# Attention and two feed-forward layers on one core: a rebuilt opening for the first two units, and VectorE's low half of the gate moved within every slot

## The chip, the cores and the metric

The kernel runs on one core of a Trainium2 chip. The metric is the device time of one execution in microseconds (us), median over runs. The five engines are named as in the profile: PE (TensorE, with PEld its weight loads), DVE (VectorE), ACT (ScalarE), POOL (GpSimd) and SP (SyncE, which here only issues DMAs); ACTq and SPq are DMA issues on the queues of ACT and SP.

## What is computed

```python
for t in range(S):                       # 4 batches, 8 heads, S = 768, head size 48
    state = alpha[:, :, t, :, None] * state + einsum('bhd,bhe->bhde', k[:, :, t], v[:, :, t])
    y[:, :, t] = einsum('bhd,bhde->bhe', q[:, :, t], state)
x = y.transpose(0, 2, 1, 3).reshape(3072, 384)
h = x @ w_in                             # 384 -> 2048
x = where(h >= 1, h, where(h <= -1, 0, (h + 1) ** 2 / 4)) @ w_out
h = x @ w_in2
out = (h * clip(h + 3, 0, 6) / 6) @ w_out2
```

## The kernel before

The 3072 tokens are cut into 8 units of 384 (half a sequence each). Every matrix product of the feed-forward layers is made of three fp32r matmuls from a high and a low half of each factor (`three`, L480). A layer and unit take 16 **slots** of 128 hidden columns. In slot s PE runs `up` of slot s + 2, the attention work put there, then `down` of slot s (L526 to L534). For each slot ACT computes the two activations of the gate, DVE the `join` (L786), ACT the high half (`g_high`, L631) and DVE the low half (`g_low`, L792); `down` of that slot and `up` two slots later wait for it.

Attention of a unit has two stages. In the **rows** stage the 12 rows of every block of 12 tokens are multiplied with each other: DVE multiplies (L682) and reduces (L686) row by row, POOL multiplies decays into keys and queries (`decay_keys`, `run_decays`, `decay_queries`, `over_second`, `over_third`), DVE forms key ends (`block_ends`, `key_ends`). SP then writes queries, keys, key ends and the reduced sums to HBM (`write_q`, `write_k`, `write_e`, `write_S`, L231 to L260), the sums in eight DMAs of runs of 48 bytes. In the **pairs** stage four pairs of heads are read back token by token (`load_tm`, `load_kS`, `load_S`, `load_v`). PE transposes a pair (`to_dims`, L375), DVE scales it (`levels`, L710), PE makes state additions and scores (`products`, L446) together with the outputs of the pair before, DVE runs the states over eight chunks (`states`, L726) and selects the scores (`keep`, L746), ACT copies the outputs into the feed-forward input (`values`, `x_high`), POOL takes its low half (`input_chunk`).

The order is written out by hand. `slots()` (L160) starts two units early: in u = -2 unit 0 has its rows, in u = -1 unit 0 has its pairs and unit 1 its rows; feed-forward begins with u = 0, and in it unit u + 1 has its pairs (in slots 0, 3, 6, 9 the transposes, in 1, 4, 7, 10 the products) and unit u + 2 its rows (`block_slots`, L46). On DVE a slot is `join`, attention and rows, `g_low` (L839 to L850). The weights of the first layer come in eight groups through three staging buffers: loaded by ACT and SP, high halves by ACT, low halves by DVE (`W_SPLIT`, L194). There is one home each for raw queries, keys, decays and products (L108 to L112, `prod` also holds the key ends), and one set of PSUM banks for the pairs.

Of the kernel before, what the change touches and what calls it, by code (L numbers as in the profile page):

```python
# [5 lines left out]
F32 = mybir.dt.float32  # L6
# [6 lines left out]
P = 128  # L13
# [16 lines left out]
STAGES = 3  # L30
# [15 lines left out]
def block_slots(u):  # L46

    first = 0 if u != -1 else 1
    return {first: (0, 1), 2: (2,), 3 if u != -1 else 4: (3,), 5: (4, 5, 6, 7), 6: (8,), 8: (9,), 9: (10, 11)}


def gated_attention_ffn(nc, q, k, v, alpha, w_in1, w_out1, w_in2, w_out2, out):
# [6 lines left out]
    with ctx:  # L59
# [3 lines left out]
        def sem(name):  # L63
# [6 lines left out]
        add_ps, score_ps = q_ps, k_ps  # L70

        wa_hi, wa_lo = sb("wa_hi", [P, FS, DM], F32R), sb("wa_lo", [P, FS, DM], F32R)
# [6 lines left out]
        prod = sb("prod", [P, 2, ROWS, D])  # L79
        sS = sb("sS", [P, GROUPS * (SUB * ROWS + SUB)])  # L80
# [25 lines left out]


        bq = x_mid[:, 5].rearrange("p c t -> p (c t)").rearrange("p (h r d) -> p h r d", h=2, r=ROWS)  # L108
        bk = x_mid[:, 6].rearrange("p c t -> p (c t)").rearrange("p (h r d) -> p h r d", h=2, r=ROWS)
        x_in = x_mid[:, 7]  # L110
        staged = x_mid[:, 0:5].rearrange("p u c t -> p (u c t)")
        ring = [ba[:, :, :, :].rearrange("p h r d -> p (h r d)")[:, j * DM:(j + 1) * DM] for j in range(3)] + \  # L112
               [prod[:, :, :, :].rearrange("p h r d -> p (h r d)")[:, j * DM:(j + 1) * DM] for j in range(3)]
# [6 lines left out]
        bq6, bk6, ba6, prod6 = groups(bq), groups(bk), groups(ba[:, :, :, :]), groups(prod[:, :, :, :])  # L120
        sS6 = sS[:, :].rearrange("p (g x) -> p g x", g=GROUPS)
        sSh = sS[:, :].rearrange("p (h x) -> p h x", h=2)

# [6 lines left out]
        s_rq, s_rk, s_ra = sem("s_rq"), sem("s_rk"), sem("s_ra")  # L130
        s_prod, s_red = sem("s_prod"), sem("s_red")
        s_kh, s_cum, s_qt, s_dd = sem("s_kh"), sem("s_cum"), sem("s_qt"), sem("s_dd")
# [5 lines left out]
        s_v = [sem("s_v0"), sem("s_v1")]  # L138
        s_T, s_DTp = sem("s_T"), sem("s_DTp")
# [6 lines left out]
        s_wraw = [sem(f"s_wraw{j}") for j in range(STAGES)]  # L146
# [10 lines left out]
        def unit_ok(a):  # L157
            return 0 <= a < UNITS

        def slots():  # L160

            return [(u, s) for u in range(-2, UNITS) for s in range(FS)]

        def staged_group(j):

            return staged[:, (j % STAGES) * FGROUP * DM:(j % STAGES + 1) * FGROUP * DM]

        def group_parts(j):

            f0 = (j // 2) * FGROUP  # L170
            hi, lo = ((wa_hi, wa_lo), (wb_hi, wb_lo))[j % 2]
            hi, lo, src = hi[:, f0:f0 + FGROUP, :], lo[:, f0:f0 + FGROUP, :], staged_group(j)
            if j % 2 == 0:
                src = src.rearrange("p (c f n) -> p f c n", c=KM, f=FGROUP)
                hi = hi.rearrange("p f (c n) -> p f c n", c=KM)
                lo = lo.rearrange("p f (c n) -> p f c n", c=KM)
            else:
                src = src.rearrange("p (f n) -> p f n", f=FGROUP)
            return hi, lo, src

        def swap_parts(j):

            f = j // 2
            hi, lo = ((wa_hi, wa_lo), (wb_hi, wb_lo))[j % 2]
            return hi[:, f, :], lo[:, f, :], ring[j % WRING]

        STAGED_BYTES = [64 if j % 2 == 0 else 16 for j in range(WGROUPS)]

        def staged_count(j):

            return sum(STAGED_BYTES[i] for i in range(j + 1) if i % STAGES == j % STAGES)


        W_SPLIT = {(-2, 11): 0, (-2, 12): 1, (-2, 13): 2, (-1, 13): 3, (-1, 14): 4, (0, 5): 5, (0, 8): 6, (0, 11): 7}  # L194
# [8 lines left out]
        def load_w(eng, j):  # L203
            f0, signal = (j // 2) * FGROUP, s_wraw[j % STAGES]
            if j >= STAGES:
                eng.wait_ge(s_w, j - STAGES + 1)
            if j % 2 == 0:
                dst = staged_group(j).rearrange("p (c n) -> p c n", c=KM)
                cols = slice(f0 * P, (f0 + FGROUP) * P)
                for r0, r1, first, step in ((0, 48, 0, 96), (48, 64, 288, 32), (64, 112, 48, 96), (112, 128, 304, 32)):  # L210
                    eng.dma_start(dst[r0:r1], rows_of(w_in1[:, cols], first, step, r1 - r0)).then_inc(signal, 16)
            else:
                eng.dma_start(staged_group(j).rearrange("p (f n) -> p f n", f=FGROUP),
                              w_out1[f0 * P:(f0 + FGROUP) * P, :].rearrange("(f p) n -> p f n", p=P)).then_inc(signal, 16)
# [8 lines left out]

        @block.sync
        def _(sp):
            def write_rows(t, dram, signal):
                for h in range(2):
                    sp.dma_start(dram[h].rearrange("p (b r) d -> (p b) (r d)", r=ROWS),
                                 t[:, h].rearrange("p r d -> p (r d)")).then_inc(signal, 16)

            def write_q(b):  # L231
                sp.wait_ge(s_qt, 3 * (b + 1))
                if b:
                    sp.wait_ge(s_tm, 64 * PAIRS * b)
                write_rows(bq, d_q, s_qo)

            def write_k(b):
                sp.wait_ge(s_kh, 5 * (b + 1))
                write_rows(bk, d_k, s_ko)

            def write_e(b):
                sp.wait_ge(s_kend, b + 1)
                if b:
                    sp.wait_ge(s_kS, 32 * PAIRS * b)
                for h in range(2):
                    sp.dma_start(d_e[h].rearrange("p (b r) d -> (p b) (r d)", r=ROWS),
                                 prod[:, h].rearrange("p r d -> p (r d)")).then_inc(s_eo, 16)

            def write_S(b):
                sp.wait_ge(s_red, ROWS * (b + 1))  # L250
                if b:
                    sp.wait_ge(s_S[0], 32 * b)
                    sp.wait_ge(s_S[1], 32 * b)
                else:
                    sp.wait_ge(s_dzero, 16 * PAIRS)
                for h, (t0, t1) in enumerate(TROWS):
                    for i in range(4):
                        dst = d_p[t0 + i * ROWS:t0 + (i + 1) * ROWS].rearrange("j p c i -> (p c) j i")
                        src = sSh[i:P:4, h, 0:ROWS * ROWS].rearrange("p (j i) -> p j i", j=ROWS)
                        sp.dma_start(dst[:, :, i * ROWS:(i + 1) * ROWS], src).then_inc(s_So, 16)  # L260

            def load_tm(n):
                a, p = n // PAIRS, ORDER[n % PAIRS]
                if n % PAIRS == 0:
                    sp.wait_ge(s_qo, 32 * (a + 1))
                    sp.wait_ge(s_ko, 32 * (a + 1))
                if n:
                    sp.wait_ge(s_T, 2 * n)
                for t, dram in ((0, d_q), (1, d_k)):
                    for h in range(2):  # L270
                        sp.dma_start(tm[0:TOK, t, :, h, 0:D], dram[h, p].rearrange("(t k) d -> k t d", k=TOK)).then_inc(
                            s_tm, 16)
# [758 lines left out]
```

## Time and profile before

| | us |
|---|---|
| runs | 1075.63, 1075.97, 1078.85 (median 1075.97) |
| profiled execution, its own time | 1073.86 |
| span of the profile | 1072.1 |
| PE busy | 950.6 (89%) |
| DVE busy | 608.0 (57%) |
| ACT busy | 419.0 (39%) |
| POOL busy | 247.0 (23%) |

The profile comes from one execution; its own time is 1.8 us above its span. Busy shares are means over stages with different limits, so the stages are read apart: the opening until the first activation of the first layer, eight units of that layer, eight of the second.

### The profile page before, as it was taken

To read this page: it belongs to the slowest core of one execution; us is meant where nothing else is said; L and a number is where in the kernel's file an instruction comes from. 1 tells how busy PE (TensorE), PEld (TensorE's weight loads), DVE (VectorE), ACT (ScalarE), POOL (GpSimd) and SP (SyncE) were. 2 spreads that over 40 slices of the span, in tenths; PEclk is the share of its full clock that TensorE was granted. 3 is DMA by queue.
4 is the path that set the end of the run, shared out by engine and by line. 5 is a ranking of instruction groups with operands and counts; after the bars stand their busy time and mean duration, and the time that the engine had idled before them with its cause. 6 is when DMAs were issued, how large, how long until landed. Compare 5 with 4: busy or idle time off the path is not lost.

```text
span 1072.1 us, 24088 instructions
## 1 busy us (share of the span) xinstructions
PE 950.6 (89%) x9864; PEld 926.6 (86%) x9864; DVE 608.0 (57%) x1223; ACT 419.0 (39%) x801; POOL 247.0 (23%) x296
## 2 busy tenths in 40 slices
PE   0025788999999999999999999999999999999998
PEld 0024687989989989899899999999999999999998
DVE  5638568687685895868855466533433343434343
ACT  1101434535444454454454554333333333333332
POOL 5233532242322432324220143210101010101000
PEclk9999899999999999999999999999999999999999
DMA  8573761824527338354252224000000000000000
GB/s 191 139 139 59 170 116 35 187 56 118 106 57 162 60 82 156 60 133 88 48 125 58 58 67 125 1 1 24 23 1 23 1 23 1 23 1 23 1 23 23
DMA packets 164910, 74.62 MB, mean 70 GB/s; under 512 B 132864, under 2 KB 150976, under 8 KB 164800
## 3 DMA queue, kind: packets, MB, share of 16 engines
q1 hardware_dynamic: 154576, 57.15, 23.9%
q10 hardware_dynamic: 10224, 15.93, 6.6%
q8 instruction: 78, 1.28, 0.5%
q14 instruction: 32, 0.26, 0.1%
HBM read 51.12 MB, written 20.74 MB: 67 GB/s over the span
## 4 chain that ended last, share of the span: by engine, by line
PE 57%; DVE 3%; issue 1%; ACT 1%; ACTq 0%; DVEq 0%
PE acc_ps L481 9%; PE h_ps L481 9%; PE h_ps L483 9%; PE acc_ps L483 9%; PE h_ps L482 9%; PE acc_ps L482 9%; PE at_ps L442 1%; DVE prod L682 1%; PE at_ps L400 1%; PE at_ps L431 1%; DVE sS L686 1%; PE at_ps L412 0%; ACT g L623 0%; PE at_ps L383 0%; ACT g L626 0%
## 5 line engine op out<-in xcount | busy, mean ns | idle before, releaser
L790 DVE SCALAR_TENSOR_TENSOR h_ps<-g,h_ps 128x384 f32<-128x384 f32 x256 | 143.5, 560 | 274.5 <-ACT g L628 169.1
L543 ACT ACTIVATE g_hi<-h_ps 128x384 fp32r<-128x384 f32 x256 | 125.5, 490 | 133.5 <-DVE h_ps L790 133.0
L481 PE MATMUL h_ps<-x_hi,wa_hi 128*128 128x384 f32 x384 | 132.2, 344 | 20.3 <-DVE g_lo L796 20.2
L628 ACT ACTIVATE g<-h_ps,half_bias 128x384 f32<-128x384 f32 x128 | 74.5, 582 | 179.6 <-PE h_ps L483 179.6
L481 PE MATMUL acc_ps<-g_hi,wb_hi 128*128 128x384 f32 x384 | 136.0, 354 | 1.0 <-DVE x_mid L819 1.0
L623 ACT ACTIVATE g<-h_ps,half_bias 128x384 f32<-128x384 f32 x128 | 74.3, 581 | 148.5 <-PE h_ps L483 135.4
L483 PE MATMUL h_ps<-x_hi,wa_lo 128*128 128x384 f32 x384 | 130.4, 340 | 0.0
L482 PE MATMUL h_ps<-x_lo,wa_hi 128*128 128x384 f32 x384 | 130.3, 339 | 0.0
L483 PE MATMUL acc_ps<-g_hi,wb_lo 128*128 128x384 f32 x384 | 129.5, 337 | 0.8 <-issue 0.8
L482 PE MATMUL acc_ps<-g_lo,wb_hi 128*128 128x384 f32 x384 | 129.1, 336 | 0.0
L481 PE MATMUL acc_ps<-wa_hi,g_hi 128*128 128x384 f32 x384 | 128.7, 335 | 0.0
L481 PE MATMUL h_ps<-x_hi,wb_hi 128*128 128x384 f32 x384 | 128.3, 334 | 0.1
L483 PE MATMUL h_ps<-x_hi,wb_lo 128*128 128x384 f32 x384 | 128.3, 334 | 0.0
L482 PE MATMUL acc_ps<-wa_lo,g_hi 128*128 128x384 f32 x384 | 128.3, 334 | 0.0
L483 PE MATMUL acc_ps<-wa_hi,g_lo 128*128 128x384 f32 x384 | 128.3, 334 | 0.0
L482 PE MATMUL h_ps<-x_lo,wb_hi 128*128 128x384 f32 x384 | 128.3, 334 | 0.0
L798 DVE SCALAR_TENSOR_TENSOR g_lo<-h_ps,g_hi 128x384 fp32r<-128x384 f32 x128 | 71.4, 558 | 71.3 <-ACT g_hi L543 71.3
L481 PEld LDWEIGHTS h_ps<-x_hi,wa_hi 128*128 128x128 f32 x384 | 73.5, 192 | 25.6 <-DVE g_lo L796 14.7
L796 DVE TENSOR_TENSOR g_lo<-h_ps,g_hi 128x384 fp32r<-128x384 f32 x128 | 70.6, 551 | 42.0 <-ACT g_hi L543 41.9
L682 DVE TENSOR_TENSOR prod<-x_mid 128x384 f32<-128x384 f32 (+3 forms) x96 | 80.7, 841 | 19.1 <-POOL x_mid L874 8.8
L686 DVE TENSOR_REDUCE sS<-prod 128x8 f32<-128x384 f32 (+3 forms) x96 | 77.2, 804 | 4.4 <-DMA d_p<-sS 1.1
L383 PE MATMUL at_ps<-ident,tm 96*112 96x96 f32 x256 | 29.9, 265 | 55.2 <-DMA tm<-d_k 51.3
(105 smaller groups left out, 1705.8 us busy)
## 6 DMA issues: line engine op xcount, KB each, us to landing
pT<-d_p SPq DMA_DIRECT2D x32, 168.0 KB, 2.8
x_mid<-in_q ACTq DMA_DIRECT2D x32, 144.0 KB, 4.5
d_q<-x_mid SPq DMA_DIRECT2D x16, 288.0 KB, 2.5
d_k<-x_mid SPq DMA_DIRECT2D x16, 288.0 KB, 3.6
d_e<-prod SPq DMA_DIRECT2D x16, 288.0 KB, 3.3
tm<-d_q SPq DMA_DIRECT2D x64, 72.0 KB, 2.6
tm<-d_k SPq DMA_DIRECT2D x64, 72.0 KB, 2.6
kS<-d_e SPq DMA_DIRECT2D x64, 72.0 KB, 3.1
```

The costliest lines, as they stand in the source:

```text
L383: last = nc.tensor.transpose(dst[0:R, i * TOK:(i + 1) * TOK], src, ident[0:TOK, 0:TOK])
L481: nc.tensor.matmul(out_ap, hi_l, hi_r, start=start, stop=False, skip_group_check=True)
L482: nc.tensor.matmul(out_ap, hi_l, lo_r, start=False, stop=False, skip_group_check=True)
L483: return nc.tensor.matmul(out_ap, lo_l, hi_r, start=False, stop=stop, skip_group_check=True)
L543: return nc.scalar.activation(dst, src, ACT.Copy, **kw)
L623: nc.scalar.activation(g[:, s % 2, :], h_ps[:, s % 2, 0:U], ACT.Relu, bias=half_bias[:, 0:1], scale=0.5).then_inc(s_relu, 1)
L628: nc.scalar.activation(g[:, s % 2, :], h_ps[:, s % 2, 0:U], ACT.Relu, bias=half_bias[:, 1:2], scale=1.0).then_inc(s_sq, 1)
L682: nc.vector.tensor_tensor(of, keys, each, ALU.mult).then_inc(s_prod, 1)
L686: nc.vector.reduce_sum(sums, of, axis=AX.X).then_inc(s_red, 1)
L790: nc.vector.scalar_tensor_tensor(full, g[:, s % 2, :], ops[0], full, ops[1], ops[2]).then_inc(s_g, 1)
L796: ins = nc.vector.tensor_tensor(g_lo[:, s % 3, :], h_ps[:, s % 2, 0:U], high, ALU.subtract)
L798: ins = nc.vector.scalar_tensor_tensor(g_lo[:, s % 3, :], h_ps[:, s % 2, 0:U], 1.0 / 6.0, high, ALU.mult, ALU.subtract)
```

## The change

**Opening.** The rows of unit 0 run back to back on DVE, which also takes its key decays (`first_keys`), a third of its query decays and the second keys; POOL takes the key ends (`first_ends`). The pairs of unit 0 have buffers, value tiles and semaphores of their own (`tm_of`, `kS_of`, `vv_of`, `pT_of`), and pairs 1 and 3 their own PSUM banks, borrowed from the feed-forward layers (`banks`). SP and ACT share their DMAs, the sums among them. The raw rows of unit 1 have a home of their own (`home`) and are loaded at the start; its rows 0 to 3 lie among unit 0's pairs. Key ends no longer go to `prod`; third keys, third queries and key ends go to a new tile `spare`.

**First units.** Unit 1's rows 4 to 11 lie in slots 0 to 5 of the first unit of the first layer, its pairs in slots 5 to 13 (`pair_slots`), unit 2's rows in slots 6 to 14. Unit 2's pairs and unit 3's rows start one and two slots into the next unit; from unit 4's rows on the places are as before, but for key ends two slots earlier. The waits of SP and the raw loads on ACT follow.

**Weights.** Two staging buffers instead of three; all groups are loaded on ACT's queue (`W_LOAD`); low halves of groups 0 and 1 on DVE, of 2 to 7 on POOL. `wa_hi`, `wa_lo` are laid out with 2048 columns a chunk, so that in the second layer a moving operand is three runs of 128.

**Every slot.** DVE does `join`, `levels` (`far`), `g_low`, and then states, keeps and rows.

```diff
+    at = {0: [(1, 4), (1, 5)], 1: [(1, 6), (1, 7)], 2: [(1, "ends"), (1, 8)], 3: [(1, 9), (1, "keys")], 4: [(1, 10)],
+          5: [(1, 11)], 6: [(2, 0), (2, 1)], 7: [(2, 2)], 8: [(2, 3)], 9: [(2, 4), (2, 5)], 10: [(2, 6), (2, 7)],
+          11: [(2, "ends"), (2, 8)], 12: [(2, 9)], 13: [(2, "keys"), (2, 10)], 14: [(2, 11)]}
...
+    at = {2: [(2, "a")], 3: [(2, "k")], 4: [(2, "q")], 14: [(3, "a")], 15: [(3, "q")], 16: [(3, "k")]}
...
+    if a == 1:
+        return (5, 7, 9, 11), (6, 8, 10, 12), 13
+    if a == 2:
+        return (17, 20, 23, 26), (18, 21, 24, 27), 28
...
+        W_LOAD = {1: 4, 3: 5, 5: 6, 7: 7}
+        W_HIGH = {0: 3, 3: 4, 5: 5, 7: 6, 9: 7}
+        W_LOW = {1: 3, 4: 4, 6: 5, 8: 6, 10: 7}
...
+            def blocks_out(b):
+                n = PAIRS * b
+                write_k(b)
+                write_q(b)
+                write_e(b)
+                load_tm(n)
+                load_kS(n)
+                write_S(b)
+                load_v(n)
+                load_S(n)
+                load_v(n + 1)
+                load_S(n + 1)
...
+                if what == "q":
+                    if b == 2:
+                        act.wait_ge(s_eo, 32 * b)
...
+            act.wait_ge(s_eo, 32)
+            keys_in(act, 0, first_kS[0])
+            act.wait_ge(s_qo, outs(0))
+            act.wait_ge(s_ko, outs(0))
+            rows_in(act, 1, first_tm[1])
+            keys_in(act, 1, first_kS[1])
+            act.wait_ge(s_red, ROWS)
+            act.wait_ge(s_dzero, 16 * PAIRS)
+            sums_out(act, 1)
+            dims(0)
...
                 if i == 0 and b:
                     dve.wait_ge(s_So, 128 * b)
                 nc.vector.reduce_sum(sums, of, axis=AX.X).then_inc(s_red, 1)
...
-            for u, s in slots():
...
-                if u >= 0:
-                    join(u * FS + s + LAG)
-                attention(u, s)
...
-                if u >= 0:
-                    g_low(u * FS + s + LAG)
...
+            row(1, 0)
+            w_low(0)
+            levels(0)
+            w_low(1)
+            states(0)
+            levels(1)
+            row(1, 1)
+            keep(0)
...
+            levels(3)
+            first_low(0)
+            row(1, 3)
+            states(3)
+            keep(3)
...
+            for s in range(L2):
+                join(s + LAG)
+                far(s)
+                g_low(s + LAG)
+                attention(s)
```

How instructions move, at three places (in DVE's names `x_mid`, `ba` and `spare` are homes of raw rows and weights, `q` and `kd` scaled queries and keys, `sS` the sums, `St` the states).

DVE in the opening, before: from the last row of unit 0 to the scores of its first pair.

```order
L708 TENSOR_TENSOR prod<-x_mid,ebl 128x1152
L763 TENSOR_TENSOR wa_lo<-x_mid,wa_hi 128x1536
L763 TENSOR_TENSOR wb_lo<-x_mid,wb_hi 128x1536
...
L718 TENSOR_TENSOR kd<-at_ps,G 112x192
L723 TENSOR_TENSOR q<-at_ps,Q 112x192
L741 COPY St<-at_ps 112x48
L743 SCALAR_TENSOR_TENSOR St<-St,Ct,at_ps 112x48 x6
```

The same place in the change.

```order
L904 TENSOR_TENSOR prod<-x_mid 128x6x48
L908 TENSOR_REDUCE sS<-prod 128x6
L1020 TENSOR_TENSOR wa_lo<-spare,wa_hi 128x3x512
L975 TENSOR_TENSOR kd<-at_ps,G 112x192
L980 TENSOR_TENSOR q<-at_ps,Q 112x192
L1020 TENSOR_TENSOR wb_lo<-x_mid,wb_hi 128x1536
L998 COPY St<-at_ps 112x48
```

Unit 1's row 0 now stands ahead of the first levels of unit 0 (`kd`, `q`), and its reduction waits for unit 0's sums in HBM; the key ends are gone from here.

SP in the change, from unit 1's key ends to its second pair's values.

```order
L341 DMA d_e<-x_mid 128x576 x2
L356 DMA tm<-d_q 96x4x48 x2
L356 DMA tm<-d_k 96x4x48 x2
L363 DMA kS<-d_e 48x8x48 x2
L349 DMA d_p<-sS 32x12x12 x8
L370 DMA vv<-in_v 48x8x48 x2
```

The order within these is that of before; the place is new, since it now lies in slots 3 to 6 of the first feed-forward unit.

DVE in slot 9 of a later unit, before.

```order
L790 SCALAR_TENSOR_TENSOR h_ps<-g,h_ps 128x384
L718 TENSOR_TENSOR kd<-at_ps,G 112x192
L723 TENSOR_TENSOR q<-at_ps,Q 112x192
L682 TENSOR_TENSOR prod<-x_mid 128x2x384
L686 TENSOR_REDUCE sS<-prod 128x2x8
...
L796 TENSOR_TENSOR g_lo<-h_ps,g_hi 128x384
```

A slot of the same kind in the change.

```order
L1052 SCALAR_TENSOR_TENSOR h_ps<-g,h_ps 128x384
L975 TENSOR_TENSOR kd<-at_ps,G 112x192
L980 TENSOR_TENSOR q<-at_ps,Q 112x192
L1058 TENSOR_TENSOR g_lo<-h_ps,g_hi 128x384
L904 TENSOR_TENSOR prod<-x_mid 128x2x384
```

The low half has moved from behind the rows to ahead of them.

## Rows read from the trace of the kernel before

**Rows 1.** Timeline of ACT: activation of unit starts (start us, us, instruction [idle <-releaser]).

```profile
121.30 0.56 ACT L623 ACTIVATE g<-h_ps,half_bias 128x384 f32<-128x384 f32 x1
...
203.95 0.58 ACT L623 ACTIVATE g<-h_ps,half_bias 128x384 f32<-128x384 f32 x1 [2.22 <-issue]
...
274.24 0.58 ACT L623 ACTIVATE g<-h_ps,half_bias 128x384 f32<-128x384 f32 x1 [1.56 <-issue]
...
551.12 0.58 ACT L623 ACTIVATE g<-h_ps,half_bias 128x384 f32<-128x384 f32 x1 [0.98 <-PE h_ps L483]
...
616.78 0.58 ACT L623 ACTIVATE g<-h_ps,half_bias 128x384 f32<-128x384 f32 x1 [0.86 <-PE h_ps L483]
...
667.32 0.58 ACT L628 ACTIVATE g<-h_ps,half_bias 128x384 f32<-128x384 f32 x1 [0.86 <-PE h_ps L483]
```

**Rows 2.** Timeline of PE, DVE and ACT, pairs of unit 0, in order of time.

```profile
55.80 1.53 PE L383 MATMUL at_ps<-ident,tm 96*112 96x96 f32 x8 [31.65 <-DMA tm<-d_k]
...
94.68 1.52 PE L400 MATMUL at_ps<-vv,kS 48*48 48x48 f32 x32 [8.07 <-DVE q L723]
...
97.89 1.52 PE L442 MATMUL at_ps<-pT,vv 48*48 48x48 f32 x32
...
99.00 0.17 DVE L741 COPY St<-at_ps 112x48 f32<-112x48 f32 x1
...
99.45 0.99 ACT L543 ACTIVATE x_mid<-at_ps 48x384 f32<-48x384 f32 x2 [4.66 <-PE at_ps L442]
...
101.57 0.38 DVE L758 COPY_PREDICATED pT<-mask,at_ps 112x192 f32<-112x192 uint32 x1
...
104.11 0.35 DVE L723 TENSOR_TENSOR q<-at_ps,Q 112x192 f32<-112x192 f32 x1
...
111.07 1.36 PE L431 MATMUL at_ps<-q,St 48*48 48x48 f32 x28 [1.72 <-POOL q L937]
```

**Rows 3.** Page, costliest groups: busy us, mean ns | idle before, releaser.

```profile
L481 PE MATMUL h_ps<-x_hi,wa_hi 128*128 128x384 f32 x384 | 132.2, 344 | 20.3 <-DVE g_lo L796 20.2
```

**Rows 4.** Timeline of DVE, unit 0's rows: row 4, row 8, end of row 11.

```profile
22.69 0.63 DVE L682 TENSOR_TENSOR prod<-x_mid 128x384 f32<-128x384 f32 x1 [2.17 <-POOL x_mid L885]
...
28.17 1.73 DVE L682 TENSOR_TENSOR prod<-x_mid 128x768 f32<-128x768 f32 x1 [0.52 <-POOL x_mid L902]
...
37.03 0.95 DVE L686 TENSOR_REDUCE sS<-prod 128x16 f32<-128x768 f32 x1
```

**Rows 5.** DMA view: issues, KB each, median us from issue to landing.

```profile
d_e<-prod SPq DMA_DIRECT2D x16, 288.0 KB, 3.3
...
tm<-d_k SPq DMA_DIRECT2D x64, 72.0 KB, 2.6
...
vv<-in_v SPq DMA_DIRECT2D x60, 72.0 KB, 2.8
...
x_mid<-in_moe_w_in ACTq DMA_DIRECT2D x4, 288.0 KB, 10.6
d_p<-sS SPq DMA_DIRECT2D x64, 18.0 KB, 4.6
```

**Rows 6.** Timeline of ACT's queue: raw decays of a later unit issued.

```profile
332.57 2.19 ACTq L222 DMA_DIRECT2D ba<-in_alpha  x4
```

**Rows 7.** Timeline of SP's queue: the sums of units 0 and 1 issued.

```profile
50.61 7.37 SPq L260 DMA_DIRECT2D d_p<-sS  x8
...
121.39 7.21 SPq L260 DMA_DIRECT2D d_p<-sS  x8
```

**Rows 8.** Timeline of DVE: a low half that waits for nothing but ACT.

```profile
276.53 0.56 DVE L796 TENSOR_TENSOR g_lo<-h_ps,g_hi 128x384 fp32r<-128x384 f32 x1 [0.56 <-ACT g_hi L543]
```

**Rows 9.** Groups of POOL's instructions by form: busy us, mean ns | idle.

```profile
L885 POOL TENSOR_TENSOR x_mid<-x_mid,ba 128x1152 f32<-128x1152 f32 x8 | 21.1, 2634 | 14.9 <-DVE prod L682 14.8
```

**Rows 10.** Groups of PE's instructions by form: far scores, near scores.

```profile
L412 PE MATMUL at_ps<-q,kd 48*36 48x24 f32 x1024 | 25.0, 195 | 0.0
L407 PE MATMUL at_ps<-qT,kT 48*36 48x24 f32 x1024 | 24.7, 194 | 0.0
```

More of the change, by code:

```diff
@@ L29 @@
 WRING = 6
-STAGES = 3
 FGROUP = 4
@@ L450, in products @@
                 pe.wait_ge(s_kd, n + 1)
+                k = n % PAIRS
                 if k:
@@ new lines, in _ @@
+            keys_in(act, 3, first_kS[3])
+            dims(1)
+            load_w(act, 2)
+            load_w(act, 3)
+            pair_out(0)
+            dims(2)
+            dims(3)
+            pair_out(1)
+            pair_out(2)
+            w_high(2)
+            pair_out(3)
+            for i in range(LAG):
+                gate(i)
+                g_high(i)
+            for s in range(L2):
+                gate(s + LAG)
+                attention(s)
+                g_high(s + LAG)
+                if s in W_HIGH:
+                    w_high(W_HIGH[s])
+                if s in W_LOAD:
+                    load_w(act, W_LOAD[s])
+                for b, what in RAW_AT.get(s, ()):
+                    load_raw(b, what)
@@ L768, in swap_low, with far, attention @@
                 nc.vector.tensor_tensor(lo, src, hi.bitcast(F32), ALU.subtract).then_inc(s_w2, 1)
[L770 to L781 removed]
+            def far(s):
+                if s in A_AT:
+                    levels(A_AT[s])
+            def attention(s):
+                if s in B_AT:
+                    states(B_AT[s])
+                    keep(B_AT[s])
+                for b, what in ROWS_AT.get(s, ()):
+                    if what == "ends":
                         block_ends(b)
[L783 removed]
+                    elif what == "keys":
                         key_ends(b)
+                    else:
+                        row(b, what)
             def join(s):
@@ L1004, in _ @@
             pool.wait_ge(s_const, 1)
-            for u, s in slots():
-                slot(u, s)
+            for i in range(1, SUB):
+                run_decays(0, i)
+            decay_queries(0)
+            whole_blocks(0)
+            third_queries(0)
+            second_queries(0)
+            third_keys(0)
+            first_ends()
+            tables(0)
+            behind(1, 0)
+            from_chunk(0)
+            behind(1, 1)
+            from_chunk(1)
+            behind(1, 2)
+            from_chunk(2)
+            behind(1, 3)
+            from_chunk(3)
+            w_low(2)
+            for s in range(L2):
+                slot(s)
             swap_high(2 * FS - 1)
```

859 lines of the change are left out of this document (532 added, 327 removed).

## The prediction

> **What bounds the kernel now.** I read the starts of the units first [rows 1]: the first activation of the first layer stands at 121.30, unit 0 takes 82.65 (to 203.95), unit 1 70.29 (to 274.24), units 2 to 5 together 276.88 (to 551.12), unit 6 65.66, and unit 7, which has no attention beside it, 50.54, or 3.16 a slot. The second layer keeps that pace. Unit 6 has pairs beside it but no rows, and its activations wait for PE alone: 65.66 is what a unit with pairs costs when PE is the bound. So units 1 to 5 stand 18.9 above that floor, unit 0 17.0, and the opening, in which PE has little to do, is 121.3. Next the opening [rows 2]: PE's first transposes wait until 55.80 for the pair's way through HBM, and four pairs follow one behind the other until 116. Last the page's largest wait of PE for DVE [rows 3]: `up` waits 20.2 in all for the low half L796, most of it in units 0 to 5. That is all that moving it can give back to PE directly.
>
> **The rows of unit 0.** DVE took 15.3 from row 4 at 22.69 to the end of row 11 at 37.98 [rows 4]. The release of row 4, 2.17 of waiting for a POOL operation on 1152 elements, becomes a DVE operation on 384: row 4 starts at about 20.5. One more operation of 0.6 comes in (second keys). POOL now works beside these rows with some 10 us of two-input operations (estimate: a dozen, 2.6 for 1152 elements [rows 9] and less for fewer) that used to run in DVE's gaps. A product of 768 elements took 1.73 beside such a POOL operation, where the sum of the same size took 0.95 [rows 4]; I charge five such waits, 3.6. Row 11 ends at 20.5 + 15.3 + 0.6 + 3.6 = 40.
>
> **To the first levels.** Unit 1's row 0 is queued on DVE ahead of them and waits for unit 0's sums in HBM. ACT issues half of these behind eight other DMAs, the first of which wait for the written key ends. POOL ends those at about 36 (estimate: third keys follow second keys at 28, then two products beside DVE); issue 1.2, landing 3.3 [rows 5], eight DMAs at 2.19 / 4 each [rows 6], 4.4, four of the sums at 7.37 / 8 each [rows 7], 3.7, landing 4.6 [rows 5]: 53.2, less up to 1 where the other queue is empty. The reduction and one low half of the weights (about 2, twice a 768 operation) follow: first levels at 54.5. Bounds: 49 with landings at 3 and no waiting beside POOL, 60 with each landing 2 longer.
>
> **The four pairs.** PE's blocks: products with the outputs of the pair before, from 94.68 to 99.41, 4.7 [rows 2], three times; the first products without them 3.2 (94.68 to 97.89); two pairs of transposes that nothing covers, 1.5 each; the last outputs 1.4 + 1.5: 23.2. Ahead of each products DVE's two levels (0.35 each) and ACT's copy, 1.2, four times: 4.8. Behind the fourth products PE waits 4.4 more: DVE's row 3 (2.8 for its 1152 elements, by the 0.95 for 768 [rows 4]) and then states and keep (99.00 to 101.95, 2.95), with POOL's query decays ahead of its last product. At the end values 0.99, high half 0.5, low half 0.6, the last three matmuls of the first `up` 1.0 (344 ns each [rows 3]): 3.1. Sum 35.5, so the first activation comes at 90 instead of 121.3: **-31.3**.
>
> **Unit 0 of the feed-forward.** This gives much back. A slot in which DVE is the bound costs join 0.56, the wait for ACT's high half 0.56, low half 0.56 [rows 8], so 1.7, plus its rows. From the first activation: first low half at 3.0 and second at 5.9; slots 0 to 3 have 2.5, 2.5, 3.2 and 3.4 of rows, ends and key ends (a row is two operations of 0.6 or of 0.95 [rows 4], ends and key ends 1.2 and 1.4 by their size), 24.3 in all; ACT's loads in slots 1 to 3 (2.2 each, [rows 6]) and its wait for POOL, which has a low half of 1536 elements (3.5 by [rows 9]) ahead of unit 1's second keys, I put at 4.5: key ends done at 28.8. They are written (1), SP loads the pair (2) and it lands (2.6 to 4.5, the queues carry weights): PE's transposes in slot 5 at 36, where PE could have been at 22 (six slots of 3.16 behind 3.0). ACT's queue holds raw queries that wait for the same key ends to land (3.3, then 2.2 to issue), so the activation of that slot starts at 36 as well. Join, levels, low half, row 11: 42. Only then SP issues the sums, 7.2 [rows 7], and behind them the values of the pair, 1.1, landing 2.8: products in slot 6 at 53. The ten slots from there cost the floor, 65.66 - 6 x 3.16 = 46.7, less a part of slot 6 that is done: 45. Unit 0 takes 98: **+15.3**. Bounds: 85 if half the waits of 36 and 53 are covered, 107 if loads land at the slow values.
>
> **Units 1 to 7.** DVE frees PE from waits for the low half, but in each slot now sits idle for ACT's 0.56 [rows 8], which rows filled before; with some eleven busy slots a unit that is up to 6 more for DVE. Key ends two slots earlier let SP write earlier, off the raw loads. I take -1.5 for each of units 2 to 5, **-6**; bounds -14.2 (all at the floor) and +6. Unit 1: its first values come late by some 3 again, which eats its share: 0.
>
> **Costs at nothing.** The second layer's moving operand in runs of 128: near scores read theirs in runs of 12, far scores in one, 194 against 195 [rows 10]. Key ends as two operations, four more write DMAs a unit: DVE gains a fixed part of 0.1, SP is idle half of a unit; if SP were not, 2.2 us a unit by [rows 6]. Low halves on POOL: priced above only where something queues behind them.
>
> **Sum.** 1073.86 - 31.3 + 15.3 - 6 = 1051.9. The median shown is 2.1 above that execution, less than my error. I predict **1052**.
>
> **Rivals.**
> *The floor is reached.* Unit 0's transfers are covered as far as 85 (+2.4) and units 1 to 5 come to the floor within 2 each (-9): 1073.9 - 31.3 + 2.4 - 9 = 1036. For it speaks that [rows 3] names the very wait that goes; against it the idle 0.56 of DVE in every slot. Chance 0.18.
> *POOL holds DVE, or the round trips are slow.* Six low halves of 1536 on POOL, 3.5 each, 21 us, stand against DVE's products as the operation in [rows 4] did; if 12 of it reaches PE beyond what is charged, or the first levels come at 60 with later round trips as slow: 1064. The Trainium skill (GPSIMD Engine Reference, Specifications) says that the SBUF interfaces of GpSimd are shared with VectorE and that they contend with a VectorE instruction that has two SBUF inputs. By that rule all of the 21 would count, less the 4.5 charged, an estimate of 1068; the 1.73 in the row agrees with the rule, but most of DVE's work in a slot reads PSUM. Chance 0.16.
> *The weights stop ACT: slower.* Groups 4 to 7 are loaded in slots 1, 3, 5, 7 on ACT's own queue, and converted two slots later by the same engine, which stands still until they land. In the crowded opening they took 10.6 [rows 5]; two slots are 8 to 9. From a landing of 13 on each group stops the gate by over 4, and the four together stretch unit 0 past 116, which eats the whole gain: at 14 unit 0 is 118, 1078. Against it: less is in flight by then. Chance 0.07.
> *The opening is not shortened*: if unit 1's rows among the pairs hold the pairs to the old pace, the activation comes at 105, 16.3 earlier, unit 0 gives back its 15.3 and later units nothing: 1072.9, no change. Four pairs that had PE's banks to themselves took 60, so this speaks for it; that pairs 1 and 3 have banks of their own speaks against. Chance 0.04.
>
> **How the numbers follow.** Forecast (1040 to 1060) 0.55, floor 0.18, POOL or round trips 0.16, opening at the old pace 0.04, slower 0.07. The range reaches from 1028 (opening 5 better, unit 0 at 85, units near the floor) to 1068 (opening 5 worse, unit 0 at 107, nothing from later units). About 0.3%, 3 us, can be told from no change. Faster: 0.55 + 0.18 + 0.16 + 0.01 of the fourth, 0.90; same 0.03, the fourth's rest; slower 0.07. The range leaves out the last two cases.
>
> **What would show it.** First activation of the first layer near 90, its levels near 54 behind a reduction that waits for the sums; a gap of PE in slot 5 ended by the pair's transposes and a longer one in slot 6 ended by values that land behind eight DMAs of sums; unit 0 near 98, units 2 to 5 near 67.7, the second layer at 3.12 to 3.16 a slot. Wrong if unit 0 stays under 85 or exceeds 107, if later units come to 66, or if ACT waits for weights in slots 3 to 9.

## The result, and the profile after

The changed kernel takes 1099.51 us (median of 4 runs, 1097.45 to 1101.73) beside 1075.8 of the kernel before on the same chip: 1.0224 times as long, 95% interval [1.0201, 1.0246]. It is slower, and outside the range. The profiled execution took 1101.73 with a span of 1099.9, mean granted clock of TensorE 0.966 (before: 1072.1, 0.993).

The first view to read is again the starts of the units, ACT's activations in the timeline of the changed kernel (start, duration, instruction, [idle before <-releaser]); they answer to [rows 1]:

```profile
86.36 0.58 ACT L810 ACTIVATE g<-h_ps,half_bias 128x384 f32<-128x384 f32 x1 [2.01 <-PE h_ps L649]
...
196.00 0.58 ACT L810 ACTIVATE g<-h_ps,half_bias 128x384 f32<-128x384 f32 x1 [2.89 <-PE h_ps L649]
...
278.17 0.58 ACT L810 ACTIVATE g<-h_ps,half_bias 128x384 f32<-128x384 f32 x1 [1.59 <-PE h_ps L649]
...
578.08 0.58 ACT L810 ACTIVATE g<-h_ps,half_bias 128x384 f32<-128x384 f32 x1 [0.97 <-PE h_ps L649]
...
644.49 0.58 ACT L810 ACTIVATE g<-h_ps,half_bias 128x384 f32<-128x384 f32 x1 [0.86 <-PE h_ps L649]
```

Differences of such starts give this table (us, each from one profiled execution). The kernels after the second column are the experiments below.

| | before | changed | undo_low | rows_17 | row_4 | before_row4 |
|---|---|---|---|---|---|---|
| first activation | 121.30 | 86.36 | 84.93 | 85.87 | 86.48 | 121.36 |
| unit 0 | 82.65 | 109.64 | 100.01 | 101.25 | 99.79 | 80.75 |
| unit 1 | 70.29 | 82.17 | 81.75 | 73.51 | 73.77 | 68.64 |
| units 2 to 5 | 276.88 | 299.91 | 287.23 | 285.22 | 276.52 | 273.06 |
| unit 6 | 65.66 | 66.41 | 65.64 | 66.02 | 66.19 | 66.48 |
| unit 7 | 50.54 | 50.57 | 50.57 | 50.56 | 50.57 | 50.55 |
| median of the runs | 1075.8 | 1099.5 | 1077.6 | 1068.5 | 1059.8 | 1067.7 |

So the opening gave 34.9, unit 0 took 27.0 of it back, unit 1 11.9, units 2 to 5 23.0 and unit 6 0.8; the second layer kept its pace. -34.9 + 62.7 is the 27.8 between the spans.

Two groups of the page of the changed kernel show what the moved low half did (instructions | busy us, mean ns | idle before, what ended it); the first answers to [rows 3]:

```profile
L647 PE MATMUL h_ps<-x_hi,wa_hi 128*128 128x384 f32 x384 | 134.7, 351 | 13.3 <-DVE g_lo L1058 13.3
...
L1058 DVE TENSOR_TENSOR g_lo<-h_ps,g_hi 128x384 fp32r<-128x384 f32 x128 | 71.4, 558 | 93.8 <-ACT g_hi L719 93.8
```

PE's wait for the low half fell from 20.2 to 13.3, as the edit intends. DVE's own wait ahead of it, for ACT's high half, more than doubled: 93.8, where the same group before has 42.0. The waits of units 2 to 5 alone show the exchange (who waited on whom: us in all, times, longest), the kernel before first, then the changed one:

```profile
PE h_ps L481 <- DVE g_lo L796: 8.5, 9, 1.7
DVE h_ps L790 <- ACT g L626: 46.5, 32, 3.5
DVE g_lo L796 <- ACT g_hi L543: 15.7, 20, 2.3
...
PE at_ps L563 <- DVE q L980: 12.3, 9, 2.6
PE h_ps L647 <- DVE g_lo L1058: 4.1, 5, 1.5
DVE g_lo L1058 <- ACT g_hi L719: 41.5, 64, 1.4
DVE h_ps L1052 <- ACT g L813: 31.3, 19, 4.2
```

DVE now waits for ACT's high half in every one of the 64 slots, 25.8 more in all; 15.2 of that came off its wait ahead of the join, so some 11 of DVE's idle time are new. What stands behind the low half on DVE came later. PE's wait for the low half fell by 4.4 there, and a wait of 12.3 for the levels (`q`), which the kernel before does not have in these units, came in its place. Unit 4 shows one of these. Timeline of the changed kernel, DVE from the join of slot 5 to the levels of slot 6, then PE:

```profile
461.52 0.56 DVE L1052 SCALAR_TENSOR_TENSOR h_ps<-g,h_ps 128x384 f32<-128x384 f32 x1
462.64 0.56 DVE L1058 TENSOR_TENSOR g_lo<-h_ps,g_hi 128x384 fp32r<-128x384 f32 x1 [0.56 <-ACT g_hi L719]
463.11 0.55 DVE L904 TENSOR_TENSOR prod<-x_mid 128x384 f32<-128x384 f32 x1
...
467.92 0.55 DVE L1052 SCALAR_TENSOR_TENSOR h_ps<-g,h_ps 128x384 f32<-128x384 f32 x1
468.38 0.35 DVE L975 TENSOR_TENSOR kd<-at_ps,G 112x192 f32<-112x192 f32 x1
468.65 0.35 DVE L980 TENSOR_TENSOR q<-at_ps,Q 112x192 f32<-112x192 f32 x1
...
469.14 0.80 PE L563 MATMUL at_ps<-vv,kS 48*48 48x48 f32 x27 [2.13 <-DVE q L980]
...
472.59 1.11 PE L608 MATMUL at_ps<-pT,vv 48*48 48x48 f32 x21 [1.07 <-issue]
```

From join to levels are 6.86: the low half with its empty 0.56 ahead, then four rows. PE has its low half early and runs on, but then stands 2.13 for the levels of slot 6, and 1.07 a little later for something the trace doesn't name. The stretches of the same place (us, busy us of PE, PEld, DVE, ACT, POOL with counts; granted clock of TensorE, where 1.00 is 2.4 GHz; DMA share; GB/s) show what followed:

```profile
467.00:469.10 2.10, 0.01 (x1) 0.00 (x0) 1.96 (x5) 0.34 (x1) 1.53 (x2) 1.00 0.03 6
469.10:471.00 1.90, 1.86 (x128) 1.89 (x130) 1.30 (x3) 1.53 (x4) 1.90 (x2) 1.00 0.04 10
471.00:473.60 2.60, 1.53 (x38) 1.31 (x32) 2.53 (x5) 0.00 (x0) 2.10 (x3) 0.52 0.31 59
473.60:476.00 2.40, 2.40 (x10) 2.36 (x8) 2.18 (x3) 1.64 (x4) 0.58 (x1) 0.50 0.40 98
476.00:478.00 2.00, 2.00 (x8) 2.00 (x8) 1.52 (x5) 0.34 (x1) 0.43 (x1) 0.52 0.88 261
478.00:480.00 2.00, 2.00 (x13) 2.00 (x12) 1.45 (x6) 0.95 (x2) 0.00 (x0) 1.00 0.87 299
```

The clock goes from 2.4 to 1.2 GHz for 7 us: eight matmuls in 2 us where full speed does 13. Over units 2 to 5 the granted clock is 1.00 in the kernel before and 0.97 in the changed one.

### The profile page after: what moved, and what is told of

The parts are those of the page before. It is cut to its first block, busy times and chain, and to the rows that moved or that the text cites. A ratio compares the mean times of both kernels' runs of the same rounds, so it can differ in the third digit from the quotient of the medians.

```text
span 1099.9 us, 24199 instructions
## 1 busy us (share of the span) xinstructions
PE 974.5 (89%) x9864; PEld 949.3 (86%) x9864; DVE 629.5 (57%) x1231; ACT 417.4 (38%) x801; POOL 260.8 (24%) x312
## 4 chain that ended last, share of the span: by engine, by line
PE 49%; DVE 3%; issue 1%; ACT 1%; POOL 0%; DVEq 0%; ACTq 0%; POOLq 0%
PE acc_ps L647 8%; PE acc_ps L648 8%; PE acc_ps L649 8%; PE h_ps L647 8%; PE h_ps L648 8%; PE h_ps L649 8%; DVE prod L904 1%; DVE h_ps L1052 1%; ACT g_hi L719 1%; PE at_ps L608 0%; DVE sS L908 0%; DVE St L1000 0%; PE at_ps L563 0%; PE at_ps L597 0%; PE at_ps L546 0%
## 5 line engine op out<-in xcount | busy, mean ns | idle before, releaser
L647 PE MATMUL acc_ps<-g_hi,wb_hi 128*128 128x384 f32 x384 | 141.8, 369 | 5.5 <-DVE x_mid L1093 2.8
L647 PE MATMUL h_ps<-x_hi,wa_hi 128*128 128x384 f32 x384 | 134.7, 351 | 13.3 <-DVE g_lo L1058 13.3
L649 PE MATMUL acc_ps<-g_hi,wb_lo 128*128 128x384 f32 x384 | 134.5, 350 | 0.4 <-issue 0.4
L648 PE MATMUL acc_ps<-g_lo,wb_hi 128*128 128x384 f32 x384 | 134.6, 350 | 0.0
L648 PE MATMUL h_ps<-x_lo,wa_hi 128*128 128x384 f32 x384 | 132.6, 345 | 0.0
L1058 DVE TENSOR_TENSOR g_lo<-h_ps,g_hi 128x384 fp32r<-128x384 f32 x128 | 71.4, 558 | 93.8 <-ACT g_hi L719 93.8
L647 PEld LDWEIGHTS h_ps<-x_hi,wa_hi 128*128 128x128 f32 x384 | 75.9, 198 | 17.9 <-DVE g_lo L1058 10.1
L904 DVE TENSOR_TENSOR prod<-x_mid 128x384 f32<-128x384 f32 (+3 forms) x96 | 83.1, 866 | 12.2 <-POOL x_mid L1178 3.0
L647 PEld LDWEIGHTS acc_ps<-g_hi,wb_hi 128*128 128x128 f32 x384 | 76.3, 199 | 9.3 <-issue 4.4
```

The costliest lines, as they stand in the source:

```text
L647: nc.tensor.matmul(out_ap, hi_l, hi_r, start=start, stop=False, skip_group_check=True)
L648: nc.tensor.matmul(out_ap, hi_l, lo_r, start=False, stop=False, skip_group_check=True)
L649: return nc.tensor.matmul(out_ap, lo_l, hi_r, start=False, stop=stop, skip_group_check=True)
L904: nc.vector.tensor_tensor(of, keys, each, ALU.mult).then_inc(s_prod, 1)
L1058: ins = nc.vector.tensor_tensor(g_lo[:, s % 3, :], h_ps[:, s % 2, 0:U], high, ALU.subtract)
```

## The experiments

My theory after reading this was that the low half ahead of rows costs the later units. The rival was the block work's new order (ends ahead of row 8, POOL's longer products). Below, block b is the attention of unit b, so block 1's rows, sums and values are unit 1's, and pairs 4 and 5 are its first two pairs. The diffs are excerpts. First the undo (undo_low).

```diff
                 join(s + LAG)
                 far(s)
-                g_low(s + LAG)
                 attention(s)
+                g_low(s + LAG)
```

> The changed kernel with VectorE's order of the kernel before in every slot: join, levels, then states, keep and rows, and the low half last. Theory 1 (the low half ahead of the rest costs the later units: VectorE stands still until ScalarE's high half is there, the levels and states behind it come later, TensorE idles over 2 us and its clock falls to half): units 2 to 5 go back from 299.9 us to 277 to 281, unit 1 from 82.2 to 70 to 73, and unit 0 from 109.6 to 100 to 106, so 1056 to 1068 us in all. Rival 2 (the new order of a block's work and POOL's longer products cost the later units): they stay at 295 or more, and the whole at 1090 or more.

Measured: 1077.62 us, ratio to before 1.0019 [1.0002, 1.0037]; 22 us back. Unit 0 and units 2 to 5 gave 9.6 and 12.7; unit 1 gave nothing, against my expectation, and the whole stayed 10 us above my range. Its page has the instructive pair:

```profile
L1058 DVE TENSOR_TENSOR g_lo<-h_ps,g_hi 128x384 fp32r<-128x384 f32 x128 | 70.7, 553 | 40.6 <-ACT g_hi L719 40.6
...
L647 PE MATMUL h_ps<-x_hi,wa_hi 128*128 128x384 f32 x384 | 135.4, 353 | 27.7 <-DVE g_lo L1058 27.0 <-POOL x_lo L1279 0.3
```

PE waits for the low half twice as long as in the changed kernel (27.0 against 13.3), and the kernel is 22 us faster. The same place of unit 4 in its timeline, DVE then PE:

```profile
443.24 0.56 DVE L1052 SCALAR_TENSOR_TENSOR h_ps<-g,h_ps 128x384 f32<-128x384 f32 x1 [1.57 <-ACT g L813]
443.71 0.55 DVE L904 TENSOR_TENSOR prod<-x_mid 128x384 f32<-128x384 f32 x1
...
448.52 0.55 DVE L1058 TENSOR_TENSOR g_lo<-h_ps,g_hi 128x384 fp32r<-128x384 f32 x1
...
449.44 0.35 DVE L975 TENSOR_TENSOR kd<-at_ps,G 112x192 f32<-112x192 f32 x1
...
449.12 0.44 PE L647 MATMUL h_ps<-x_hi,wa_hi 128*128 128x384 f32 x1 [1.71 <-DVE g_lo L1058]
```

Join to levels is 6.20, and the rows cover ACT's high half. PE's wait of 1.71 and the 0.57 behind it leave the clock at 1.00. Over units 2 to 5 the stretches give PE 274.2 busy of 299.9 in the changed kernel and 270.0 of 287.2 here: 8.4 of the 12.7 is idle time, 4.3 longer matmuls.

The other half of the same test (before_low) puts the low half ahead in the kernel before:

```diff
                 if unit_ok(a) and s < 12 and s % 3 == 0:
                     levels(n)
+                if u >= 0:
+                    g_low(u * FS + s + LAG)
...
-                if u >= 0:
-                    g_low(u * FS + s + LAG)
```

> The kernel before with the low half taken right behind join and levels, ahead of states, keep and rows, and nothing else. Theory 1: every unit with attention beside it loses 2 to 10 us, units 2 to 5 together 15 to 25, the whole 1090 to 1115 us. Rival 2: within 4 us of the kernel before, 1072 to 1080.

Measured: 1103.16 us, 1.0246 [1.0207, 1.0284]; units 2 to 5 292.4 (+15.5), unit 0 89.3 (+6.6), unit 1 72.4 (+2.1). Done alone, this part of the change costs as much as the whole change does. The rival by itself (ends_behind; the lines of blocks 1 and 2 change alike):

```diff
-        ... (6, ("ends", 8)), ...
+        ... (6, (8, "ends")), ...
```

> The changed kernel with a block's ends behind row 8 instead of ahead of it, as in the kernel before, in every block. Theory 1: at most 1 to 2 us a unit, since VectorE's three small eT instructions (2.74 us beside POOL's products in unit 4, 0.62 before) run freer, 1090 to 1099 us. Rival 2 (this order is what holds the later units): units 2 to 5 go back by 15 us or more, below 1085.

Measured: 1096.15 us, 1.0184 [1.0150, 1.0217]; units 2 to 5 298.6. The rival falls. Which part of what stands behind the low half counts, the states or the rows (low_mid):

```diff
                 far(s)
+                if s in B_AT:
+                    states(B_AT[s])
+                    keep(B_AT[s])
                 g_low(s + LAG)
                 attention(s)
```

(`attention` then has rows only.)

> The changed kernel with the low half behind states and keep, but still ahead of the rows. Theory 1 has two parts: the states behind the low half, and VectorE's empty 0.6 us in each slot ahead of rows. If the states are the larger part, units 2 to 5 go from 299.9 us to 288 or less (undo_low: 287.2), and the whole to 1077 to 1086; if the empty time ahead of rows is, they stay at 294 or more and the whole at 1090 to 1098.

Measured: 1092.70 us, 1.0156 [1.0135, 1.0176]; units 2 to 5 301.7. So it is the low half's place ahead of the rows, with the empty time that this brings, and not its place ahead of the states; the low half's wait for ACT is still 66.7. What the whole gained on the changed kernel lies in unit 0 (103.8 against 109.6).

**What unit 1 lost.** undo_low still had unit 1 at 81.75 and unit 2 at 76.93. Its timeline, PE and then DVE:

```profile
202.24 0.92 PE L563 MATMUL at_ps<-vv,kS 48*48 48x48 f32 x32 [2.03 <-issue]
...
243.46 0.69 PE L647 MATMUL h_ps<-x_hi,wa_hi 128*128 128x384 f32 x1 [4.80 <-DVE g_lo L1058]
...
281.22 0.46 DVE L904 TENSOR_TENSOR prod<-x_mid 128x288 f32<-128x288 f32 x1 [4.88 <-issue]
```

The 2.03 I took for the values queued behind block 2's sums; no releaser is shown, but with these values ahead of the sums it was gone (v_first_2 below). The wait of 4.80 follows on slots 23 and 24: DVE had levels and block 3's four rows in the one, states, ends and row 8 in the other. The new table starts block 3's rows at slot 18 while the pairs' levels start at 17; from unit 2 on both start together. Block 4's raw loads hang on the same table, and I took the 4.88 of its row 0 for these; the changed kernel's trace names the raw keys for 2.7 of waiting at this place. The next kernel (rows_17) moves rows and raw loads together.

```diff
-    return 18 if b == 3 else FS * (b - 2)
+    return 17 if b == 3 else FS * (b - 2)
...
-    ... 14: [(3, "a")], 15: [(3, "q")], 16: [(3, "k")]}
+    ... 13: [(3, "a")], 14: [(3, "q")], 15: [(3, "k")]}
```

> undo_low with block 3's rows one slot earlier (17 in place of 18, as they stood against the pairs' levels in the kernel before) and its raw loads at 13, 14, 15 in place of 14, 15, 16; block 4's raw loads follow to 28, 29, 30. Theory 3 (what undo_low still lost in units 1 and 2 is block 3's four-row slot lying on a slot with levels, and block 4's raw rows landing late): TensorE's 4.80 us wait for a low half in unit 1 and VectorE's 4.88 us wait for raw rows in unit 2 shrink to under 2 us, unit 1 goes from 81.75 to 75 to 79 and unit 2 from 76.9 to 70 to 73. Rival 4 (unit 1 is late only because everything in unit 0 ends late): both within 1.5 us.

Measured: 1068.52 us, 0.9929 [0.9909, 0.9948], so a little faster than the kernel before. Unit 1 73.51, unit 2 71.47; neither wait is left, and 1.72 is PE's longest in unit 1. Rows and raw loads moved in one edit, so their shares are not told apart.

**What unit 0 lost.** Four kernels tried the waits of that unit. The first (v_first) builds on the changed kernel, the others (v_first_2, raw_late, w_vector) on undo_low.

```diff
                 load_kS(n)
+                if b == 1:
+                    load_v(n)
+                    load_v(n + 1)
                 write_S(b)
-                load_v(n)
+                if b > 1:
+                    load_v(n)
...
```

> The changed kernel with the values of pairs 4 and 5 loaded ahead of the eight stores of block 1's sums, in unit 0 alone. If the values queued behind the sums are what TensorE's 8.64 us idle in slot 6 of unit 0 waits for: unit 0 gives back 6 to 14 us (the idle time and part of the half clock behind it), 1086 to 1094 us, and units 1 to 7 stay within 2 us each. If the keys or the levels come as late as the values, it gives under 3 us, 1097 to 1101.

Measured: 1097.03 us, 1.0190 [1.0146, 1.0233]. Unit 0 103.9 (-5.7) in the profiled execution, which was the shortest of its four (1091.23), while the changed kernel's was the longest of its own; the medians differ by 2.5, less than the executions of either kernel do. What the trace shows is where the wait went: the one in slot 6 is gone and one of 7.89 for pair 5's rows came in slot 7. With `b < 3`:

> undo_low with the values of a block's first two pairs loaded ahead of its sums for blocks 1 and 2. In unit 1 TensorE's 2.03 us wait in slot 2 and the half clock behind it go: the interval of 10.44 us falls to 6 to 8, unit 1 to 76 to 80. In unit 0 the wait of 10.31 us in slot 6 goes, but most of it comes back in slot 7, where the transposes of pair 5 then stand behind the sums: 94 to 99 us in place of 100.0. Rival: the sums themselves gate (pair 4's scores can't be kept before they land), and unit 0 stays within 1.5 us.

Measured: 1075.63 us, 0.9999 [0.9984, 1.0014]. Unit 0 98.3, unit 1 80.2, at the edge of what I expected: the 2.03 went, and a wait of 3.33 for a low half came in the next slot. In unit 0 PE waited 9.87 in slot 7. The median is 2 us below undo_low's, but the intervals of the two overlap.

```diff
-    at = {2: [(2, "a")], 3: [(2, "k")], 4: [(2, "q")], ...
+    at = {3: [(2, "a")], 4: [(2, "k")], 5: [(2, "q")], ...
```

> undo_low with block 2's raw loads one slot later (slots 3, 4, 5 in place of 2, 3, 4). If ScalarE, which stands still at their issue until POOL and the end keys' stores are done, delays unit 0: its waits of over 2 us at the issue of raw rows shrink, and unit 0 goes from 100.0 to 94 to 98 us. If those waits lie beside the pair's loads and the sums anyway: 99 to 101 us.

Measured: 1081.17 us, 1.0052 [1.0032, 1.0072]; unit 0 103.0. A miss: PE's waits in slots 2 to 5 (3.21, 3.85 and 4.38) add up to more than in undo_low (1.63, 4.50 and 1.80).

```diff
@@ VectorE, w_low(j)
                 dve.wait_ge(s_whi, j + 1)
+                dve.wait_ge(s_w, j)
@@ POOL, slot(s)
-                if s in W_LOW:
-                    w_low(W_LOW[s])
@@ VectorE, loop over s
                 attention(s)
+                if s in W_LOW:
+                    w_low(W_LOW[s])
                 g_low(s + LAG)
```

> undo_low with the low halves of weight groups 3 to 7 on VectorE, at the end of their slots ahead of the low half, in place of POOL. If VectorE stands still beside POOL's 3.5 us subtractions (in the changed kernel one 384-element product took 3.62 us in place of 0.55 and one of 768 elements 3.36), the sums of block 1 come 2 to 5 us earlier although VectorE gets five subtractions of 1.8 us, and unit 0 goes from 100.0 to 95 to 99 us. Rival: VectorE's added 9 us make it later, 102 to 108 us.

Measured: 1075.68 us, 1.0012 [0.9997, 1.0027]; unit 0 101.4. Neither side: unit 0 is 1.3 longer and the whole 2 shorter, with intervals that overlap undo_low's. What DVE gains by not standing beside POOL and what it spends on five subtractions were not separated.

**A version that beats both.** PE's 1.7 for the low half of slot 5 stands in the kernel before too (1.72 in each of units 1 to 5). Row 4 can go into the slot before it (row_4):

```diff
-        ... (5, (4, 5, 6, 7)), ...
+        ... (4, (4,)), (5, (5, 6, 7)), ...
```

> rows_17 with row 4 of blocks 3 to 7 moved one slot ahead, out of the slot with four rows into the one with states before it, where VectorE stood still 1.58 us for ScalarE's square in the kernel before. If the four rows are what makes TensorE wait 1.7 us for a low half once in each of units 1 to 5, that wait falls under 0.7 us and each of these units gives back 1 to 3 us, 1060 to 1066 us in all. Rival: the row makes the states' slot late in its place, and the time stays within 3 us of rows_17's 1068.5.

Measured, on rows_17: 1059.80 us, 0.9856 [0.9840, 0.9872]. Units 2 to 5 276.5, at a clock of 1.00; the wait is 0.48 in unit 4. Units 2 to 4 gave 1.1 to 1.6 each; unit 1 gave nothing (73.77), against my expectation, and unit 5 gave 4.5, where a stretch of 10.2 us at half clock that rows_17 has is gone:

```profile
432.65 0.45 PE L647 MATMUL h_ps<-x_hi,wa_hi 128*128 128x384 f32 x1 [0.48 <-DVE g_lo L1058]
```

The same row alone in the kernel before (before_row4):

```diff
+    if u >= 0:
+        return {0: (0, 1), 2: (2,), 3: (3,), 4: (4,), 5: (5, 6, 7), 6: (8,), 8: (9,), 9: (10, 11)}
```

> The kernel before with row 4 of blocks 2 to 7 moved from the slot with four rows into the states' slot before it, and nothing else. What this takes off the kernel before is not the changed kernel's: by TensorE's wait of 1.7 us for a low half in that slot of units 1 to 5 it is 1 to 2 us a unit, 1065 to 1071 us, and the new opening's share of row_4's 15 us is then 5 to 11. If the row only helps behind the new opening, it stays at 1073 to 1077.

Measured: 1067.69 us, 0.9945 [0.9929, 0.9962]. So some 6 to 7 of row_4's 15 us (7.2 by the medians, 5.9 by the ratio) have nothing to do with the change, and what is left of the change, once its two faults are out, is worth some 8 to 10 (1067.7 to 1059.8 by the medians). By units, against before_row4: -34.9, then +19.0 in unit 0, +5.1 in unit 1, +3.5 in units 2 to 5. Last, everything together (together): row_4 with the values of blocks 1 and 2 and the rows of pair 5 ahead of the sums.

```diff
+                if b < 3:
+                    load_v(n)
+                    load_v(n + 1)
+                if b == 1:
+                    load_tm(n + 1)
                 write_S(b)
...
```

> row_4 with the values of blocks 1 and 2 ahead of their sums, and the rows of pair 5 for the transposes ahead of block 1's sums too. v_first_2 moved TensorE's 10.31 us wait in slot 6 of unit 0 to 9.87 us in slot 7, behind the sums: with pair 5's rows ahead too, what is left of it is the sums' own way to pair 4's scores, 3 to 6 us, unit 0 takes 92 to 97 us, and the whole 1053 to 1062 us. Rival (pair 4's scores, kept only when the sums have landed, hold slot 7 as long): unit 0 97 us or more, within 3 us of row_4.

Measured: 1061.47 us, 0.9872 [0.9855, 0.9889]; unit 0 97.8. No gain over row_4; the rival was right. Its timeline, DVE and PE in unit 0:

```profile
140.65 0.36 DVE L1019 COPY_PREDICATED pT<-mask,at_ps 112x192 f32<-112x192 uint32 x1 [11.19 <-DMA pT<-d_p]
...
141.56 1.50 PE L554 MATMUL at_ps<-ident,tm 96*112 96x96 f32 x8 [10.03 <-DVE pT L1023]
```

With values and rows there early, PE waits until pair 4's scores can be kept, and these wait for block 1's sums to go to HBM and come back. In undo_low, row_4, v_first_2 and this kernel the first selection of pair 4's scores starts 52 to 54 after the first activation, whatever is queued ahead of the sums. SP also took longer to issue these eight here, 9.53 against 5.91 in row_4; which of the loads ahead of them did that was not tried.

## Why the prediction was wrong, step by step

Between the forecast of 1051.9 for the profiled execution and its 1101.7 lie some 50 us. The opening brought -3.6 of them, unit 0 +11.7, unit 1 +11.9, units 2 to 5 +29.0 and unit 6 +0.8. The range had a slip of its own: "opening 5 worse, unit 0 at 107, nothing from later units" adds up to 1072, not 1068, and the +6 that the later units could cost stands in neither end. The measured time lies beyond that as well.

**To the first levels, the four pairs: right.** Row 11 of unit 0 ended at 38.5 (forecast 40). DVE's two rows in the changed kernel:

```profile
47.81 0.46 DVE L908 TENSOR_REDUCE sS<-prod 128x6 f32<-128x288 f32 x1 [8.72 <-DMA d_p<-sS]
...
49.84 0.35 DVE L975 TENSOR_TENSOR kd<-at_ps,G 112x192 f32<-112x192 f32 x1
```

The reduction does wait for the sums, and the first levels stand at 49.84 instead of 54.5: that is near the bound of 49. The reduction came 5.4 ahead of the sum of 53.2: the store of the key ends was issued at 33.87, where I had POOL done at 36, the four sums took 2.72 to issue instead of 3.7, and they landed in 3.0 instead of 4.6. The four pairs took 36.5 (forecast 35.5). -34.9 against -31.3.

**Unit 0 of the feed-forward: its waits right, what follows them mis-sized.** PE's idle times there, in the changed kernel:

```profile
123.63 1.53 PE L546 MATMUL at_ps<-ident,tm 96*112 96x96 f32 x8 [7.62 <-DMA tm<-d_k]
...
139.12 1.12 PE L563 MATMUL at_ps<-vv,kS 48*48 48x48 f32 x22 [8.64 <-issue]
```

They end 37.3 and 52.8 after the first activation; I had put 36 and 53. Some of that is luck: the store of the key ends was issued 32.0 after the first activation, where I had them done at 28.8, and SP issued the sums in 5.8 instead of 7.2. The step that failed is "The ten slots from there cost the floor ... 45": they took 56.9, and 51.2 in undo_low (133.71 to 184.94). About 6 of the 12 are the low half's. In those 56.9 PE is idle for 7.4, and 21.2 of its busy time lie in stretches with a granted clock of 0.50; at full clock they would take half of that, so some 10.6 are the clock's (an estimate, as far as PE sets the pace there). In undo_low it is 5.1 idle and 11.7 at half clock. PE's clock over the whole unit was 0.80, 0.88 in undo_low and 0.92 before; I had charged idle time and no slower clock behind it. The unit's 109.6 passed the 107 that I had named as a sign of being wrong.

**Units 1 to 7: the step that turned the sign.** I wrote that DVE "sits idle for ACT's 0.56", "up to 6 more for DVE" a unit, and then took -1.5 a unit for PE. The price was about right: DVE's wait for the high half rose by 25.8 in units 2 to 5, 6.4 in each (51.8 over the seven units with pairs beside them). What failed was taking it as covered. The rows no longer lay in ACT's round trip, so the levels behind the rows came later, PE's wait went from the low half (8.5 to 4.1) to the levels (0 to 12.3), and the clock fell (1.00 to 0.97). -6 became +23.0 (bound +6); undo_low gives 12.7 back, before_low shows +15.5 alone. Of the other 10.3, rows_17 gives 5.5 in unit 2 and takes 3.3 in unit 5, where one slot of 10.29 stands: behind the same wait of 2.07 for a low half, rows_17 has 10.2 us at half clock there and undo_low 3.4. Of the 8.3 by which rows_17 still stands above the kernel before, 4.2 are in unit 5; the other 4.1 stay open. row_4 ends at 276.5, but by work that the kernel before could move as well.

**Unit 1, "0", failed too.** It lost 11.9, of which 8.2 go with block 3's rows in slot 17 and the raw loads that move with them. I had looked at the values that land late, worth 1.6 in v_first_2 (one execution of each), and not at the one unit whose rows and levels are out of step in the new table.

**Costs at nothing** held for the second layer: its units stay at 50.0, so its strided moving operand costs nothing, and unit 6 moved by 0.8. One cost is missing there. In the changed kernels three small DVE operations of 128x32 (`eT`) run beside POOL's products: over units 2 to 5 they take 11.0 us in undo_low and 2.5 in the kernel before, 2.1 more a unit. Whether any of that reaches PE was not shown.

**The rivals.** POOL does hold DVE. Timeline of the changed kernel, POOL and DVE in unit 0:

```profile
94.98 3.50 POOL L1297 TENSOR_TENSOR wb_lo<-x_mid,wb_hi 128x1536 fp32r<-128x1536 f32 x1 [11.99 <-ACT wb_hi L719]
...
95.27 3.62 DVE L904 TENSOR_TENSOR prod<-x_mid 128x384 f32<-128x384 f32 x1
```

A product that takes 0.55 took 3.62 and ended 0.4 behind POOL's subtraction. By the Trainium skill (GPSIMD Engine Reference, Specifications) GpSimd's SBUF interfaces are shared with VectorE, and the two contend when a VectorE instruction has two SBUF inputs. This row agrees. Whether it set any of the time is not shown: w_vector took five such subtractions off POOL and came out within 2 us of undo_low, but it put them on DVE. The weights never stopped ACT: it stood at the issue of block 2's raw loads, 5.42 and 4.59, and issuing these a slot later gained nothing (raw_late). That the slower side could come through DVE's own order was no rival of mine, though [rows 8] held its price.

## What to carry to other kernels

A wait that the profile names can be made shorter and the kernel slower: before moving an operation to the front of an engine's queue, ask what now fills the round trip that it waits for, and what stood behind it. Work moved ahead is free only if the operation that it passes is late for nobody; here four rows passed by a low half made the next levels late. When a table is rebuilt, compare how each unit's rows lie against its pairs: the unit that is out of step with the others is where to look first, and spreading the fullest slot (row 4) gave 6 to 9 us, in the kernel before as in the changed one, about as much as is left of the whole rebuilt opening.

## What was not expected of the hardware

In unit 4 of the changed kernel PE stood 2.13 and 1.07, with 2.4 us of matmuls between. It looks as if the two gaps together had brought the clock down. The stretches around the fall say otherwise:

```profile
470.80:471.10 0.30, 0.30 (x25) 0.30 (x21) 0.30 (x1) 0.00 (x0) 0.30 (x1) 0.98 0.17 27
471.10:471.50 0.40, 0.40 (x11) 0.26 (x7) 0.40 (x2) 0.00 (x0) 0.40 (x2) 0.50 0.79 144
```

The clock is down from 471.1, 2.0 behind the end of the first gap, and the second opens only at 471.5. Single gaps were followed by it too: one of 1.90 in unit 3 was followed by half clock from 396.0 to 402.8, and one of 1.73 in unit 1 by half clock from 269.7 to 273.1. But the gap of 2.29 in unit 5 was followed by none, nor was the 1.71 in unit 4 of undo_low. So in these runs the length of one gap does not tell whether the clock falls, and what does stays open. The price: from 471.1 to 477.9 PE is busy for 5.7, and at 2.4 instead of 1.2 GHz that work would take half, so about 2.9 are lost (an estimate). What the 1.07 waits for, in the middle of 32 matmuls that need nothing new, stays open too: no releaser is shown, and at this place there is 0.57 in undo_low and 1.01 in one unit of before_row4, both without a fall of the clock.

Small DVE operations suffer beside POOL as large ones do: a copy of 32 elements a row took 1.01 in unit 4 of the changed kernel (472 us, POOL on 384 elements), 0.18 in the kernel before.
